# Every third attention tile: the low half of the transposed probabilities formed on TensorE and copied by ScalarE

### What is the reference?

```python
scores = scale * np.matmul(q, k.transpose(0, 1, 3, 2))
thresh = np.max(scores, axis=-1, keepdims=True) - tau
scores = np.where(scores >= thresh, scores, -1000000000.0)
scores = scores - np.max(scores, axis=-1, keepdims=True)
attn = np.exp(scores)
attn = attn / (np.sum(attn, axis=-1, keepdims=True) + 1e-09)
attn_out = np.matmul(attn, v)
...
h = x @ w_in           # x: (2304, 512), w_in: (512, 2048)
g = np.where(h >= 1, h, np.where(h <= -1, 0.0, (h + 1) ** 2 / 4))
x = g @ w_out
h = x @ w_in2
out = (h - np.tanh(h)) @ w_out2
```

### What was edited?

In every third tile (`i % 3 == 2`, 48 of 144) VectorE doesn't subtract. TensorE, at the end of its list for that step, multiplies the high half by a negated identity and adds it to the transposed tile in PSUM, in two matmuls of 384 and 256 columns; ScalarE copies the sum out as the low half, after the exponential in its own list. The next transposes wait for that copy in the same way as for the subtraction. The transposes are written as matmuls with the accumulation left open in those tiles. Twelve small columns become slices of one tensor, and a negated identity is made once on VectorE.

```diff
-        tau_col = sb(ctx, "tau_col", [P, 1])
...
+        columns = sb(ctx, "columns", [P, 22])
+        tau_col = columns[:, 0:1]
...
+            neg_ident = sb(att, "neg_ident", [P, P], F32R)
...
+        def rest_on_pe(i):
+            return i % 3 == 2
+        def rest_count(b, i):
+            return TPP * PPB // 3 * b + i // 3 + 1
...
+            def pt_rest_copy(b, i):
+                r = i % TPP
+                if not rest_on_pe(i):
+                    return
+                act.wait_ge(pt_rest, rest_count(b, i))
+                nc.scalar.activation(pt_slots(1, r), pt_source(r), ACT.Copy).then_inc(
+                    pt_lo_done, 1)
...
-                (TILE_LAG, NTILE, exponent),
+                (TILE_LAG, NTILE, exponent), (TILE_LAG + 3, NTILE, pt_rest_copy),
...
             def pt_low(b, i):
                 n = TPP * PPB * b + i
                 r = i % TPP
+                if rest_on_pe(i):
+                    return
                 dve.wait_ge(pt_hi_done, n + 1)
...
                 for lo, hi in PIECES:
                     for kt in range(lo, hi):
-                        last = nc.tensor.transpose(ps_pt[:, pt_column(kt):pt_column(kt) + P],
-                                                   prob[:, i % 3, kt * P:(kt + 1) * P], ident[:])
+                        last = nc.tensor.matmul(
+                            ps_pt[:, pt_column(kt):pt_column(kt) + P],
+                            prob[:, i % 3, kt * P:(kt + 1) * P], ident[:], start=kt == lo,
+                            stop=kt == hi - 1 and not rest_on_pe(i), is_transpose=True,
+                            skip_group_check=True)
                     last.then_inc(pt_ready, 1)
+
+            def turn_rest(b, i):
+                n = TPP * PPB * b + i
+                r = i % TPP
+                if not rest_on_pe(i):
+                    return
...
+                pe.wait_ge(pt_hi_done, n + 1)
+                for lo, hi in PIECES:
+                    high = pt_slots(0, r, (lo, hi))
+                    if r == 8:
+                        high = high.rearrange("p h k c -> p k h c")
+                    last = nc.tensor.matmul(ps_pt[:, pt_column(lo):pt_column(hi)], neg_ident[:],
+                                            high, start=False, stop=True, skip_group_check=True)
+                last.then_inc(pt_rest, 1)
...
-                (SCORES_LAG, NTILE, scores), (0, NSTEP, first_hidden)]))
+                (SCORES_LAG, NTILE, scores), (TILE_LAG + 3, NTILE, turn_rest),
+                (0, NSTEP, first_hidden)]))
```

More of the change, by code:

```diff
@@ L103, in fused_attention_mlps @@
         ident = sb(ctx, "ident", [P, P])
-        tau_col = sb(ctx, "tau_col", [P, 1])
[L105 to L113, removed]
+        columns = sb(ctx, "columns", [P, 22])
+        tau_col = columns[:, 0:1]
+        tau_big = columns[:, 1:2]
+        tau_eff = columns[:, 2:3]
+        q_scale = columns[:, 3:4]
+        neg_max = columns[:, 4:8]
+        thresh = columns[:, 8:12]
+        row_sum = columns[:, 12:16]
+        row_inv = columns[:, 16:20]
+        neg_one = columns[:, 20:21]
+        half_col = columns[:, 21:22]
         with ExitStack() as att:
@@ L175, in fused_attention_mlps @@
         pt_lo_done = sem("pt_lo_done")
+        neg_ready = sem("neg_ready")
+        pt_rest = sem("pt_rest")
         o_ready = sem("o_ready")
@@ L765, in _ @@
             dve.wait_ge(tau_steps, 3)
+            dve.wait_ge(ident_ready, 1)
+            nc.vector.tensor_scalar(neg_ident[:], ident[:], -1.0, None, ALU.mult).then_inc(
+                neg_ready, 1)
             for x in range(4):
@@ L949, in turn_prob @@
                     for kt in range(lo, hi):
-                        last = nc.tensor.transpose(ps_pt[:, pt_column(kt):pt_column(kt) + P],
-                                                   prob[:, i % 3, kt * P:(kt + 1) * P], ident[:])
-                    last.then_inc(pt_ready, 1)
+                        last = nc.tensor.matmul(
[3 more added lines that the diff above has]
+                            skip_group_check=True)
+                    last.then_inc(pt_ready, 1)
+            def turn_rest(b, i):
[3 more added lines that the diff above has]
+                    return
+                if isinstance(n, int) and n < 3:
+                    pe.wait_ge(neg_ready, 1)
+                pe.wait_ge(pt_hi_done, n + 1)
[6 more added lines that the diff above has]
+                last.then_inc(pt_rest, 1)
             def group(g, kts):
```

### What does the profiler show before the change?

One profiled execution on the slowest core, in us unless ns is written; L12 is line 12 of the kernel. 1 busy time (PEld: TensorE's weight loads), 2 busy tenths in 40 slices (PEclk: granted clock), 3 DMA queues, 4 the chain that ended last, 5 costly groups with the idle time before them and its releaser, 6 DMA issues.

```text
span 1252.0 us, 25340 instructions
## 1 busy us (share of the span) xinstructions
PE 1171.4 (94%) x8624; PEld 1125.2 (90%) x8624; DVE 799.9 (64%) x1947; ACT 527.6 (42%) x1201; POOL 369.3 (30%) x431
## 2 busy tenths in 40 slices
PE   5898888888888899999999999799999999999998
PEld 5787777777778799999899999799999999999998
DVE  5999989999997855555455556874434343443432
ACT  5888878878874433333233333221211212112121
POOL 4776666666678700000000004960000000000000
PEclk9999999999999999999899999899999999999999
DMA  6524423424314300000000001320000000000000
GB/s 144 121 61 87 86 59 85 86 58 95 74 34 142 93 1 1 1 1 1 3 1 1 1 1 51 115 71 1 20 7 14 20 1 21 3 18 20 1 19 20
DMA packets 88740, 51.32 MB, mean 41 GB/s; under 512 B 59696, under 2 KB 76080, under 8 KB 88624
## 3 DMA queue, kind: packets, MB, share of 16 engines
q1 hardware_dynamic: 88624, 49.82, 16.5%
HBM read 30.93 MB, written 4.72 MB: 28 GB/s over the span
## 4 chain that ended last, share of the span: by engine, by line
PE 69%; DVE 19%; issue 8%; ACT 2%; POOL 1%; DMA 1%; SPq 0%; DVEq 0%; POOLq 0%; ACTq 0%
PE ps_y L1009 29%; PE ps_h L992 29%; DVE prob L803 7%; PE ps_pt L950 3%; PE ps_scores L937 3%; PE ps_o L969 2%; DVE g_lo L843 2%; DVE pt_second L793 2%; DVE g_hi L840 2%; DVE pt_first L793 1%; ACT mid L667 1%; DVE act_out L830 1%; PE ps_out L1021 1%; DVE mid L827 1%; DVE thresh L786 1%
## 5 line engine op out<-in xcount | busy, mean ns | idle before, releaser
L1009 PE MATMUL ps_y<-g_hi,w_late 128*128 128x288 f32 x1536 | 336.5, 296 | 11.1 <-DVE g_lo L843 11.0
L992 PE MATMUL ps_h<-x_halves,w_late 128*128 128x288 f32 x2304 | 338.9, 295 | 4.3 <-DVE mid L827 4.3
L992 PEld LDWEIGHTS ps_h<-x_halves,w_late 128*128 128x128 f32 x2304 | 317.6, 188 | 4.7 <-issue 4.7
L1009 PEld LDWEIGHTS ps_y<-g_hi,w_late 128*128 128x128 f32 x1536 | 256.5, 188 | 14.5 <-DVE g_lo L843 14.5
L1009 PE MATMUL ps_y<-g_lo,w_late 128*128 128x288 f32 x768 | 226.5, 295 | 0.0
L670 ACT ACTIVATE act_out<-ps_h 128x288 f32<-128x288 f32 x128 | 52.6, 411 | 318.3 <-PE ps_h L992 318.3
L840 DVE CAST g_hi<-act_out 128x288 fp32r<-128x288 f32 x256 | 99.3, 388 | 98.6 <-PE ps_y L1009 93.2
L834 DVE TENSOR_TENSOR act_out<-ps_h,act_out 128x288 f32<-128x288 f32 x128 | 58.5, 457 | 144.8 <-ACT act_out L670 144.8
L843 DVE TENSOR_TENSOR g_lo<-act_out,g_hi 128x288 fp32r<-128x288 f32 x256 | 139.6, 545 | 8.9
L1009 PEld LDWEIGHTS ps_y<-g_lo,w_late 128*128 128x128 f32 x768 | 144.7, 188 | 0.0
L937 PE MATMUL ps_scores<-k_stack,q_stack 128*128 128x288 f32 x640 | 120.4, 316 | 22.2 <-DVE prob L803 20.0
(11 more groups left out here) (73 smaller groups left out, 1822.3 us busy)
## 6 DMA issues: line engine op xcount, KB each, us to landing
k_stack<-k_stack SPq DMA_DIRECT2D x64, 144.0 KB, 2.4
w_raw<-in_moe_w_in_dram SPq DMA_DIRECT2D x24, 256.0 KB, 2.9
w_raw<-in_moe_w_out_dram SPq DMA_DIRECT2D x24, 256.0 KB, 3.1
o_swap<-o_parts SPq DMA_DIRECT2D x32, 144.0 KB, 2.4
out_dram<-out_rows_sb SPq DMA_DIRECT2D x24, 192.0 KB, 2.1
qk_raw<-in_q_dram SPq DMA_DIRECT2D x15, 288.0 KB, 3.8
qk_raw<-in_k_dram SPq DMA_DIRECT2D x15, 288.0 KB, 4.9
v_raw<-in_v_dram SPq DMA_DIRECT2D x32, 128.0 KB, 2.4
```

What stands on the lines that cost most here:

```text
L992: last = nc.tensor.matmul(ps_h[:, c % 2, 0:TOK], w_in_block(w, c, kt), x_halves[:, xslot, x, kt, :], start=kt == 0 and (w, x) == (0, 0), s ...
L1009: last = nc.tensor.matmul(ps_y[:, j, 0:TOK], w_out_block(w, c, j), (g_hi, g_lo)[g][:, c % 2, :], start=c == 0 and (w, g) == (0, 0), stop=c ...
```

### How fast was the old version?

| | before |
|---|---|
| device time, median of 3 runs | 1256.31 us (1256.31, 1258.32, 1256.31) |
| profiled execution, span (the record has no device time of its own for it) | 1252.0 us |
| TensorE busy | 1171.4 us (94%) |
| VectorE busy | 799.9 us (64%) |
| ScalarE busy | 527.6 us (42%) |
| GpSimd busy | 369.3 us (30%) |
| chain that ended last | TensorE 69%, VectorE 19%, issue 8% |

### Faster or slower?

Run time went up by 4.3%.

The changed kernel takes 1310.27 us (1309.9 to 1311.46) against 1256.31 us: 54.0 us more, a ratio of 1.0427 with a 95% interval of 1.0411 to 1.0443. The prediction was 1282 us, with a range to 1302.

A forecast was written before the change was run, and what follows sets the result against it. Attention was taken as bound by VectorE's work and, close by, the loop through one PSUM tile. Three tiles at 8.0 us against 7.55, taken as 0.55 more, 48 times, added 26 us with MLPs unchanged: 1282 us, range 1252 to 1302.

The forecast's parts named there:

- the loop through the PSUM tile: In attention, transposes, high copies, subtraction, next transposes; every third tile was to take about 3.2 or 3.5 us against 2.37.
- The loop as the whole mechanism: In attention's two still-subtracting tiles, 0.81 us off VectorE was not to shorten the loop; the third tile's loop gets longer.
- Three tiles in 3.3 + 2 x 2.35 = 8.0 us: Three attention tiles after the change, against 7.55 us by the average or 7.1 by the step shown: 0.45 to 0.9 more.
- 0.55 us each and not more, since VectorE's new slack takes up irregular waits: In attention, freed VectorE time absorbs some present waits, so 0.55 us was taken from 0.45 to 0.9: 48 x 0.55 = 26 us.
- The cost of the added work: In every third attention tile, TensorE's 640 added columns cost about 0.45 us and ScalarE's copy about 0.75 with its wait.
- The other side, 1237 us with VectorE alone setting the pace: In attention, the longer loop overlaps VectorE's other work; 48 x 0.4 us come off; faster by over 0.2% had chance 0.14.

### Why was the prediction wrong in its size?

The change made the kernel 54 us slower, 1256.31 to 1310.27 us. The main cause: the matmuls that make the low half stand behind the scores in TensorE's list, and ScalarE, whose list runs in order, has its copy waiting for them and everything else behind that copy. ScalarE idled for 35.7 us in these waits, and TensorE then for 41.6 us until the copy let the next transposes into the one PSUM tile. With the two matmuls ahead of the scores and nothing else changed the kernel took 1273.04 us, against 1254.58 for the kernel before in that series, and these idle times fell to 1.0 and 10.8 us: some 35 of the 54 us come from the matmuls' place in the list.

- **Forecast slower, since the loop through the PSUM tile gets longer in every third tile.** Right. Before, transposes, copies, subtraction and next transposes followed in 2.37 us with hardly a gap; after, one such step took 3.44 us.
- **The loop as the whole mechanism.** Too narrow. When the end of the matmuls, and not ScalarE's copy, let the next transposes in, these came 2.71 us after the last ones, and yet the kernel took 1293.97 us: their high copies, behind ScalarE's late copy, started 1.59 us after them instead of the 0.55 us of the step shown for the kernel before. With that copy left out as well it took 1266.3 us. So the delay reaches the next tile by two ways, the PSUM tile and ScalarE's list, and to open one leaves the other.
- **Three tiles in 3.3 + 2 x 2.35 = 8.0 us: the step that failed.** It took the average of before, 7.55 us for three tiles (nine in 22.64; the stretches shown give 7.5 to 7.9), as the base, but the best step shown for the two tiles that still subtract. Nine tiles took 25.6 us after the change, 8.53 for three: the third tile 3.48 (3.54, 3.60 and 3.29), and the two others 2.53 each, as before. The step of 2.37 us was one of the shortest; 2.64 and 2.92 are in every nine, and the change doesn't touch them. Base and sum must be of the same steps; then the forecast is 3.3 - 2.48 = 0.8 us each, or 39 us. This is some 13 us more than the 26 forecast; the third tile, 3.48 instead of 3.3, gives 9 more, and the jumps below 8.
- **0.55 us each and not more, since VectorE's new slack takes up irregular waits.** Fell. The six ordinary steps of nine took 15.2 us, as before. With the added matmuls left out and the copy straight behind the high copies, VectorE had its 0.82 us less and the loop was 2.27 us long, and the kernel still took 1267.6 us against 1254.58. The steps of 2.64 and 2.92 us come in every nine tiles alike, so they are no irregular waits, and an idler VectorE didn't shorten them.
- **The cost of the added work.** TensorE's 640 columns were put at 0.45 us and took 0.45; the copy was put at 0.75 with its wait and took 0.70, with 0.15 more to the next transposes. In a place where nobody waits the matmuls cost next to nothing: with the copy behind the exponential the kernel took 1273.04 us with them and 1271.68 us without.
- **The other side, 1237 us with VectorE alone setting the pace.** Not so, as far as the same run of 1267.6 us tells: VectorE had less to do and nothing came off. But ScalarE had 0.71 us more to do there, and its high copies came up to 1.4 us after the transposes; no run takes work off VectorE without adding some elsewhere.
- **Left out of the sum: the loop's two jumps.** 8 us. At a jump ScalarE and VectorE stood for 1.1 to 2.3 us with no releaser once before, and twice after; TensorE's granted clock was at 0.50 for some 10 us behind each, where before it was so for 3.4 us behind the first alone. With all of the change but the split the second standstill was gone, and the kernel took 1254.92 us against 1255.66. Neither the matmuls nor the copy are needed for it: it is there in the two kernels without the matmuls (1271.68 and 1267.6 us) and in the one whose loop has no late copy (1266.3 us). What these share, and the kernel without it doesn't, is that VectorE's list lacks the 48 subtractions; how that makes both engines stand a second time isn't shown. The Trainium skill, page "Runtime: NRT & Kernel Launch", section "Instruction fetch mechanics", says that a taken branch to a target outside the pages held on the chip waits for the target page to be fetched; the standstills right behind the jump agree with it, and so does the DMA queue of kind instruction (q14), which after the change moves 6 packets from 289.4 to 296 us, around the second jump, and 6 in the 107 us that follow; but no run here shows that the engines wait for them.

The Trainium skill, page "TensorE: Matmul & The Clock Gate", section "Architectural detail: the array is 16× 32×32, not 1× 128×128", says that the queues of ScalarE and VectorE are strictly first in, first out. The trace agrees: in one step of the changed kernel ScalarE stood for 0.47 us, from 315.91 to 316.38, before the copy of the low half, although the next copy of q in its list, 0.50 us, had its input from 314.77 on.

What stays open: with the matmuls ahead of the scores the kernel still loses some 18 us. By its trace some 5 of them lie at the jumps and the others in the steps between, where the causes weren't told apart. And some 5 us of the 57.7 between the spans of the profiled executions lie in the MLPs, which the change doesn't touch; from the last mask to the end they took 864 to 875 us in the kernels run here. That wasn't followed up.

### What carries over to other kernels?

Work that moves to another engine lands at a place in that engine's list, and an engine in order passes each wait on to all that stands behind it: price the place, not only the instruction. Here the same two matmuls cost some 35 us less ahead of the scores than behind them. And where steps differ, take the base and the sum from the same steps; a step that looks typical may be the shortest of the pattern.

### What did the runs show of the hardware that was not expected?

Slack on one engine did not even out a delay on another, where both feed a buffer of one tile: from 110 to 190 us VectorE's busy time fell from 74.31 to 60.29 us of 80, with 27 tiles instead of 30 or 31, and the six steps of nine without the split took 15.2 us, as before.

Behind a loop's jump ScalarE and VectorE stood with no releaser once in the kernel before (1.1 and 2.3 us), and twice in all six kernels with the split (1.1 to 2.5 us each time); with the rest of the change alone it was once again.

At the second jump of the changed kernel TensorE was busy for 0.62 of 2 us, and then had a granted clock of 0.50 for 10 us. The kernel before, busy for 1.08 and 0.97 of 2 us in two neighbouring stretches there, kept 1.00 at its second jump, and had 0.50 for 3.4 us behind its first.
